# Attention in quarters of the array, its state updates one slot later, inside a feed-forward kernel

**Trace summary.** One profiled execution on the slowest core, in us unless ns is written; L12 is line 12 of the kernel. 1 busy time (PEld: TensorE's weight loads), 2 busy tenths in 40 slices (PEclk: granted clock), 3 DMA queues, 4 the chain that ended last, 5 costly groups with the idle time before them and its releaser, 6 DMA issues.

```text
span 917.4 us, 12938 instructions
## 1 busy us (share of the span) xinstructions
PE 902.8 (98%) x4954; PEld 760.0 (83%) x4954; DVE 504.2 (55%) x885; ACT 293.1 (32%) x535; POOL 65.6 (7%) x65
## 2 busy tenths in 40 slices
PE   8999999999999999999999999999999999999998
PEld 6889998878887888788888888888888888888886
DVE  6888875665655555564222364445445454454443
ACT  2443232223222222322244432322332323322322
POOL 7140000000000000000025420000000000000000
PEclk8999999999999999999999999999999999999999
DMA  7654322212111222310022220100200200200101
GB/s 225 193 161 142 93 72 67 70 48 83 48 48 48 83 55 52 91 39 9 9 73 100 104 69 1 40 30 1 69 1 1 69 0 1 70 1 1 34 1 35
DMA packets 50701, 53.62 MB, mean 58 GB/s; under 512 B 8784, under 2 KB 44368, under 8 KB 50640
## 3 DMA queue, kind: packets, MB, share of 16 engines
q1 hardware_dynamic: 47648, 39.69, 15.6%
q0 software_dynamic: 2304, 12.58, 3.8%
q10 hardware_dynamic: 688, 0.52, 0.2%
HBM read 38.62 MB, written 9.44 MB: 52 GB/s over the span
## 4 chain that ended last, share of the span: by engine, by line
PE 94%; DVE 3%; POOL 1%; issue 1%; DMA 1%; ACT 0%; SPq 0%; DVEq 0%; POOLq 0%
PE h_ps L925 14%; PE h_ps L927 14%; PE h_ps L926 14%; PE o_ps L942 14%; PE o_ps L941 14%; PE o_ps L940 14%; PE s_ps L858 3%; PE a_ps L898 3%; PE a_ps L889 2%; PE a_ps L875 2%; PE a_ps L865 1%; DVE q_k_decay L666 1%; POOL w_lo L463 1%; DMA q_k_decay<-qkd 0%; DVE running L643 0%
## 5 line engine op out<-in xcount | busy, mean ns | idle before, releaser
L775 DVE TENSOR_TENSOR g_lo<-g,g_hi 128x512 fp32r<-128x512 f32 (+1 forms) x208 | 135.0, 649 | 237.0 <-ACT g_hi L561 82.0
L925 PE MATMUL h_ps<-x_hi,w_hi 128*128 128x512 f32 (+1 forms) x624 | 238.0, 381 | 7.4 <-DVE x_lo L755 5.6
L927 PE MATMUL h_ps<-x_hi,w_lo 128*128 128x512 f32 (+1 forms) x624 | 232.8, 373 | 0.0
L942 PE MATMUL o_ps<-g_hi,w_lo 128*128 128x512 f32 (+1 forms) x624 | 232.7, 373 | 0.0
L926 PE MATMUL h_ps<-x_lo,w_hi 128*128 128x512 f32 (+1 forms) x624 | 232.6, 373 | 0.0
L941 PE MATMUL o_ps<-g_lo,w_hi 128*128 128x512 f32 (+1 forms) x624 | 232.6, 373 | 0.0
L940 PE MATMUL o_ps<-g_hi,w_hi 128*128 128x512 f32 (+1 forms) x624 | 232.6, 373 | 0.0
L549 ACT ACTIVATE g<-h_ps 128x512 f32<-128x512 f32 (+1 forms) x112 | 60.1, 537 | 261.1 <-PE h_ps L927 261.1
L925 PEld LDWEIGHTS h_ps<-x_hi,w_hi 128*128 128x128 f32 x624 | 117.4, 188 | 30.2 <-DVE x_lo L755 7.3
L941 PEld LDWEIGHTS o_ps<-g_lo,w_hi 128*128 128x128 f32 x624 | 117.5, 188 | 20.8
L940 PEld LDWEIGHTS o_ps<-g_hi,w_hi 128*128 128x128 f32 x624 | 117.5, 188 | 20.7
(11 more groups left out here) (79 smaller groups left out, 482.3 us busy)
## 6 DMA issues: line engine op xcount, KB each, us to landing
w_raw<-w_layers POOLq DMA_DIRECT2D x16, 768.0 KB, 4.8
q_k_decay<-qkd SPq DMA_DIRECT2D x32, 224.0 KB, 4.1
x_raw<-x_mid SPq DMA_DIRECT2D x6, 768.0 KB, 5.9
x_mid<-y_out SPq DMA_DIRECT2D x5, 768.0 KB, 4.3
q_k_decay<-qkd SPq DMA_DIRECT2D x16, 227.5 KB, 3.2
q_k_decay<-qkd SPq DMA_DIRECT2D x32, 112.0 KB, 2.6
x_raw<-y_pair SPq DMA_DIRECT2D x68, 48.0 KB, 2.0
v_t<-v_pairs SPq DMA_DIRECT2D x16, 192.0 KB, 4.3
```

What stands on the lines that cost most here:

```text
L775: nc.vector.tensor_tensor(g_lo[:, j % G_SLOTS, 0:n], g[:, s, 0:n], g_hi[:, j % G_SLOTS, 0:n].bitcast(F32), ALU.subtract).then_inc(g_lo_rea ...
L925: mm(ps, w_hi[:, m, cols], x_hi[:, blk % 2, k, 0:n], start=(k == 0), stop=False)
L927: last = mm(ps, w_lo[:, m, cols], x_hi[:, blk % 2, k, 0:n], start=False, stop=(k == KT - 1))
L942: last = mm(ps, w_lo[:, m, cols], g_hi[:, s, 0:n], start=False, stop=(m == STEPS - 1))
```

**Timings so far.**

- median of three runs: 919.87 us (917.97 to 920.75)
- the profiled execution: 919.15 us, its span 917.4 us
- TensorE busy in matmuls: 902.8 us (98%), 4954 records
- VectorE busy: 504.2 us (55%)
- ScalarE busy: 293.1 us (32%)
- GpSimd busy: 65.6 us (7%)
- mean granted TensorE clock: 0.996 of full speed

**Reference program.**

```python
for t in range(S):
    state = alpha[:, :, t, :, None] * state + einsum('bhd,bhe->bhde', k[:, :, t], v[:, :, t])
    y[:, :, t] = einsum('bhd,bhde->bhe', q[:, :, t], state)
x = y.transpose(0, 2, 1, 3).reshape(B * S, H * D)
h = x @ moe_w_in;   x = maximum(0.01 * h, h) @ moe_w_out
h = x @ moe2_w_in;  out = where(h > 0, h, exp(minimum(h, 0)) - 1) @ moe2_w_out
```

**Modification.** Scores are computed for each half of 64 tokens of a chunk apart, so that all of a job's score, update and value products have at most 64 rows and 64 columns of weights and name one of four quarters of the array (by head and by half). Scores take half of their banks, and updates and results the other half. The state is carried from half to half, in more steps on VectorE, with one head's columns per row instead of a block-diagonal of both. The multiplication by a head mask is gone. The state's share has two groups of products, the second behind a wait on the first. A job's updates move to the slot after its scores, behind the first product; jobs from the ninth on start one slot earlier. The transposes are done for every chunk. Job 1's result, copied and moved in two parts by pair before, is copied by half, one half on VectorE. Masks and copies of the results are cut to match.

```diff
@@ -93,7 +94,7 @@
             if d - 2 < len(EARLY_SLOTS):
                 JOB_SLOT[d] = EARLY_SLOTS[d - 2]
             else:
-                JOB_SLOT[d] = STEPS * (blk - 1) + SPACING * (i - 1)
+                JOB_SLOT[d] = STEPS * (blk - 1) + SPACING * (i - 1) - 1
     FIRST_JOBS = 2 * FIRST_LAYER[0]
     SLOT_JOB = {slot: d for d, slot in JOB_SLOT.items()}
@@ -103,6 +104,8 @@
         near = d >= 2 + len(EARLY_SLOTS) and d + 1 in JOB_SLOT
         ATTEND_AT[JOB_SLOT[d + 1] if near else slot + 2] = d
     ATTEND_SLOT = {d: slot for slot, d in ATTEND_AT.items()}
+    STATES_AT = {slot + 1: d for slot, d in SLOT_JOB.items()}
+    assert all(slot < ATTEND_SLOT[d] for slot, d in STATES_AT.items())
     assert FIRST_JOBS == 2
...
         def banks(d):
-            if d == 1:
-                return o_ps[0], o_ps[1], o_ps[2]
-            return s_ps[0], s_ps[1], a_ps
-        def scores_of(d):
-            return scores if d % 2 == 0 else part
+            return (o_ps[0], o_ps[1]) if d == 1 else (s_ps[0], s_ps[1])
+        def turned_bank(d):
+            return o_ps[2] if d == 1 else a_ps
+        def update_banks(d):
+            if d < FIRST_JOBS:
+                return ((h_ps[0], h_ps[1]), (a_ps, o_ps[2]))[d]
+            return banks(d)
+        def updates_of(d, half):
+            return update_banks(d)[half][0:ROWS, HQ:HQ + GROUPS * DH].rearrange("p (u c e) -> p u c e", u=2, c=UNIT)
+        def result_of(d, half):
+            return banks(d)[half][0:ROWS, HQ:2 * HQ].rearrange("p (i t) -> p i t", i=GROUPS)
+        def y_half(d, half):
+            return y_pair[:, d % 2, :].rearrange("p (i h t) -> p i h t", i=GROUPS, h=2)[:, :, half, :]
+        def scores_of(d, head):
+            return (scores if d % 2 == 0 else part)[:, head, 0:HQ]
+        def attends_with_next(d):
+            return d in ATTEND_SLOT and ATTEND_SLOT[d] == JOB_SLOT.get(d + 1)
         def last_unit(d):
             return place(d)[1] == PER_BATCH - 1
-        def turned_groups(d):
-            return [(u, c) for u in range(2) for c in range(UNIT) if not (last_unit(d) and c == UNIT - 1)]
+        def seen_later(d, c, half):
+            return not (last_unit(d) and c == UNIT - 1 and half)
+        def sees_state(d, c, half):
+            return place(d)[1] > 0 or c > 0 or half > 0
         def joined_after(d):
@@ -304,7 +329,7 @@
         def steps_after(d):
-            return sum((2, 4, 3)[place(e)[1]] for e in range(d + 1))
+            return sum((5, 6, 5)[place(e)[1]] for e in range(d + 1))
...
@@ -695,19 +697,21 @@
             def mask_scores(d):
                 dve.wait_ge(scores_ready, d + 1)
+                if d >= FIRST_JOBS:
+                    dve.wait_ge(y_copied, d)
                 wait(dve, y_ready, d - 1)
-                allowed = causal[:].unsqueeze(1).to_broadcast([P, GROUPS, P])
+                allowed = causal[:].unsqueeze(1).to_broadcast([P, GROUPS, HALF])
                 for head in range(2):
-                    nc.vector.copy_predicated(scores_of(d)[:, head, :].rearrange("p (g t) -> p g t", g=GROUPS), allowed,
-                                              banks(d)[head][:, 0:QK].rearrange("p (g t) -> p g t", g=GROUPS)
+                    nc.vector.copy_predicated(scores_of(d, head).rearrange("p (g t) -> p g t", g=GROUPS), allowed,
+                                              banks(d)[head][:, 0:HQ].rearrange("p (g t) -> p g t", g=GROUPS)
                                               ).then_inc(scores_masked, 1)
             def carry_state(d):
                 s, u0 = place(d)[1], pairs_of(d)
-                updates = banks(d)[2][0:ROWS, 0:GROUPS * 2 * DH].rearrange("p (u c h e) -> p u c h e", u=2, c=UNIT, h=2)
-                now = state[:, u0:u0 + 2, :].rearrange("p u (h e) -> p u h e", h=2)
-                kept = head_decay[:, d % 2].rearrange("p (u c) h -> p u c h", u=2)
+                now = state[:, u0:u0 + 2, :]
+                kept = chunk_decay[:, d % 2].rearrange("p (u c) -> p u c", u=2)
                 def stepped(instruction):
                     nonlocal steps_done
@@ -716,25 +720,29 @@
                     dve.wait_ge(state_steps, steps_done)
-                def seen(c):
-                    return state_in[:, :, c, :].rearrange("p u (h e) -> p u h e", h=2)[:, :, :, 0:DH]
+                def seen(c, half):
+                    return state_in[:, half, :, c, 0:DH]
                 def decayed(c):
-                    return kept[:, :, c, :].unsqueeze(3).to_broadcast([ROWS, 2, 2, DH])
+                    return kept[:, :, c].unsqueeze(2).to_broadcast([ROWS, 2, DH])
                 dve.wait_ge(updates_ready, d + 1)
-                dve.wait_ge(heads_decayed, d + 1)
+                dve.wait_ge(decays_joined, joined_after(d))
                 wait(dve, y_ready, d)
-                if s == 0:
-                    stepped(nc.vector.tensor_tensor(seen(1), updates[:, :, 0], decayed(1), ALU.mult))
-                else:
-                    stepped(nc.vector.tensor_tensor(seen(0), now, decayed(0), ALU.mult))
-                    stepped(nc.vector.tensor_tensor(now, seen(0), updates[:, :, 0], ALU.add))
-                    stepped(nc.vector.tensor_tensor(seen(1), now, decayed(1), ALU.mult))
-                if not last_unit(d):
-                    stepped(nc.vector.tensor_tensor(now, seen(1), updates[:, :, 1], ALU.add))
+                for c in range(UNIT):
+                    if sees_state(d, c, 0):
+                        stepped(nc.vector.tensor_tensor(seen(c, 0), now, decayed(c), ALU.mult))
+                        stepped(nc.vector.tensor_tensor(seen(c, 1), seen(c, 0), updates_of(d, 0)[:, :, c], ALU.add))
+                    else:
+                        stepped(nc.vector.tensor_copy(seen(c, 1), updates_of(d, 0)[:, :, c]))
+                    if seen_later(d, c, 1):
+                        stepped(nc.vector.tensor_tensor(now, seen(c, 1), updates_of(d, 1)[:, :, c], ALU.add))
                 assert steps_done == steps_after(d)
+            def copy_other_half(d):
+                dve.wait_ge(y_ready, d + 1)
+                nc.vector.tensor_copy(y_half(d, 1), result_of(d, 1)).then_inc(other_half_copied, 1)
...
                     make_low(slot + 1)
-                if slot - 1 in SLOT_JOB:
-                    carry_state(SLOT_JOB[slot - 1])
+                if slot in STATES_AT:
+                    carry_state(STATES_AT[slot])
                 if slot + 1 in SLOT_JOB and SLOT_JOB[slot + 1] > 2:
                     scale(SLOT_JOB[slot + 1])
                 for m in DVE_LOWS.get(slot, ()):
...
@@ -843,69 +845,101 @@
             def score(d):
-                a, qt, kt = banks(d)[2], q_of(d), k_of(d)
+                qt, kt = q_of(d), k_of(d)
                 pe.wait_ge(prepared, prepared_after(d))
-                if d > 1:
+                if d >= FIRST_JOBS:
                     pe.wait_ge(scores_masked, 2 * d)
-                if d == 2:
-                    pe.wait_ge(y_copied, 2)
+                    if not attends_with_next(d - 1):
+                        pe.wait_ge(y_copied, d)
                 for i in range(GROUPS):
-                    cols = slice(i * P, (i + 1) * P)
-                    for head in range(2):
-                        rows = slice(head * ROW_B, head * ROW_B + DH)
-                        last = mm(banks(d)[head][:, cols], kt[rows, cols], qt[rows, cols], start=True, stop=True)
+                    for half in range(2):
+                        cols = slice(i * P + half * HALF, i * P + (half + 1) * HALF)
+                        for head in range(2):
+                            rows = slice(head * ROW_B, head * ROW_B + DH)
+                            last = mm(banks(d)[head][half * HALF:(half + 1) * HALF, i * HALF:(i + 1) * HALF],
+                                      kt[rows, cols], qt[rows, cols], start=True, stop=True)
                 last.then_inc(scores_ready, 1)
-                if d > 1:
-                    pe.wait_ge(y_copied, d)
-                for u, c in turned_groups(d):
-                    i = u * UNIT + c
-                    last = nc.tensor.transpose(a[:, i * ROWS:(i + 1) * ROWS], kt[:, i * P:(i + 1) * P], ident[:])
+                if d >= FIRST_JOBS:
+                    pe.wait_ge(turn_copied, d)
+                for i in range(GROUPS):
+                    last = nc.tensor.transpose(turned_bank(d)[:, i * ROWS:(i + 1) * ROWS], kt[:, i * P:(i + 1) * P],
+                                               ident[:])
                 last.then_inc(turned, 1)
             def update_states(d):
-                a = banks(d)[2]
                 pe.wait_ge(turn_copied, d + 1)
                 pe.wait_ge(v_loaded[d % NB], load_count(d, 1))
-                for u, c in turned_groups(d):
-                    i = u * UNIT + c
-                    cols = slice(i * 2 * DH, (i + 1) * 2 * DH)
-                    last = mm(a[0:ROWS, cols], k_turned[:, i * ROWS:(i + 1) * ROWS], v_t[:, d % NB, cols],
```

(157 more changed lines are left out.)

**Forecast.** The prediction took TensorE to bound the kernel, busy for 902.8 of 917.4 us. Saving 11 us over 22 jobs, less 4 us for longer stalls, it forecast 913 us, range 902 to 931, with chance 0.53 of faster.

**Outcome.** New time over old: 0.9919, so faster.

The changed kernel takes 913.76 us (median of seven runs, 908.68 to 914.93) against 920.64 us for the kernel before (seven runs, 917.97 to 920.91). The ratio is 0.9919, with an interval of 0.9894 to 0.9944. Two of the seven runs lie at 908.68 and 909.27 us, with a mean granted clock of 0.992 and 0.994, the other five between 913.00 and 914.93 us, with 0.988 to 0.990.

A forecast was written before the change was run, and what follows sets the result against it.

The forecast's parts named there:

- Smaller products: Attention jobs inside the feed-forward: a middle job falls from 4.28 to 3.57 us, mean saving 0.50 us, 11 us for 22.
- the state's share: In a middle job on TensorE: 32 records at an estimated 30 ns each, as only two quarters work at a time.
- Values and scores: In a middle job on TensorE: estimated at 18 ns a record, 32 records each, as were the updates.
- Four quarters overlap: TensorE's 64-column records: 55 ns needed alone, about 14 ns each with four quarters at once; 18 ns was estimated.
- Stalls of the six early jobs: One 256-column product follows their updates, while the state takes five or six dependent steps, not two to four: 4 us added.
- The strongest way to the other side: 68 small products replacing 28 may be bound by weight loads or issue: 30 ns a record, about 938 us; slower had 0.35.

**Why the prediction came out right, and which of its terms did not.**

The forecast was 913 us, 902 to 931; the kernel takes 913.76 us. The main cause of the measured gain, though, was not in the forecast: it is the place of the jobs, the pieces of attention between the feed-forward's slots. The first layer's later jobs stand one slot earlier, and so VectorE splits the input of three new blocks a slot before TensorE needs it, where it made TensorE wait 1.6 us and lose 1.9 us in all each time. With this one line put into the old kernel, and nothing else, it took 914.17 us against 919.32 (ratio 0.9941); with the line taken out of the change, it took 927.11 us, slower than the kernel before, since the rest of the change makes those waits twice as long. With the line in, the other terms together nearly cancel. That the forecast lies within 1 us of the time is luck.

- **Smaller products, reckoned at 0.50 us a job and 11 us for 22 jobs.** The mechanism was right. A full job, one in the middle of a sequence, held TensorE for 3.39 us in place of 4.28, and with the slower product behind its updates it saves about 0.7 us; 0.71 was forecast. But 16 later jobs together saved 5.85 us, 0.37 each: 0.7 in the middle of a sequence, 0.3 at its start and 0.15 at its end, where the forecast's terms give 0.71, 0.52 and 0.28. The mis-sized term is the state's share: 30 ns a record was assumed with two quarters at work, and it measured 42 ns (1.34/32), 1.34 us where the old products took 0.88. Values and scores came out better than assumed (13 and 15 ns against 18), the updates at 19; in a full job this made up for it. A job at the start of a sequence skipped half of the state's share before and now skips a quarter, so that its share went from 0.44 to 1.14 us. A job at the end skipped half of its updates before and now skips a quarter, at 25 ns a record (0.59/24).
- **Four quarters overlap.** With the values' products reordered so that neighbours share a quarter, their part took 1.25 us instead of 0.43 and the kernel 930.07 us, in one run. The overlap is what carries these products, as far as that order shows it: it also keeps 16 records in a row on one bank, where the bank changed after every four, and no run separates the two.
- **Stalls of the six early jobs, reckoned at 4 us.** The mechanism was right and the size too high. TensorE waited ahead of the state's share in all six, 0.65 us in two and some 0.36 us in four, 2.7 us in all, where it had waited 0.77 us once before: 2.0 us more. From the first slot to slot 30 the change lost 2.4 us in the profiled pair, but an estimated 1.7 us of that is the low clock (0.57 for 4 us) behind a wait of 1.79 us for the low part of a weight. The kernel before had a like wait (1.5 us) and no low clock behind it. With the updates put back ahead of the first product the stalls went, 1.9 us of waits for the masks came in their place, and the kernel took 908.17 us; but in that run the wait for the weight had gone too, and the order itself is worth 1.3 us up to slot 22, set against two runs that were also without it.
- **The start, not reckoned at all: 3.7 us in the profiled pair.** The state's first multiply reads two tensors in on-chip memory, where the old one read the update from the accumulator. It stood from 14.42 to 17.61 us behind GpSimd's subtractions, TensorE idled 1.96 us, and the granted clock stayed at 0.51 from 20 to 31 us, where it had been 1.00 before. With GpSimd held back, the multiply took 0.26 us, the first slot came 1.2 us after that of the kernel before, and the kernel took 909.83 us. The 3.7 us are not all the change's: in another execution of the same early code, with no hold-back, the multiply waited for one subtraction only (0.92 us) and the first slot came 2.1 us after, and two executions of the old early code lie 1.8 us apart there. The Trainium skill, "SBUF — State Buffer", section "SBUF: two separate sides", states that VectorE with two such inputs and GpSimd take a shared port by exclusive lock, so that the later one waits for the whole instruction; the 3.19 us against 0.27 us agree, though here the multiply waited for two subtractions in a row.
- **The three waits at block starts, not reckoned: -5.7 us.** The forecast put the earlier slot at nothing. The list of TensorE's waits before had 5.6 us for the low part of the input, 4.8 of them at these three starts, and was not followed to what the earlier slot does to it.

In the two traces the sum is 3.74 + 2.39 - 5.85 - 5.68 = -5.40 us. The forecast's two terms, smaller products and early stalls, came to -7 us and measured -3.5 (2.39 - 5.85); the two that it lacked came to -1.9 (3.74 - 5.68). In this pair the second two made up for half of what the first two had too much. By the medians the change gains 6.9 us, and executions of the same early code lie up to 4.8 us apart by slot 22, so an agreement within 1 us says nothing for the terms.

The strongest way to the other side, that 68 small products would be bound by issue or weight loads at 30 ns a record, did not occur where four quarters work (13 to 19 ns in a full job). The state's share, which uses two in turn, came at 42 ns, for a reason that no run shows.

Left open: why the state's share is no closer than 42 ns, since its order, its two quarters and the wait between its groups were not varied (neighbours in it name different quarters and different banks, and yet are no closer than the 39 ns of the reordered values); why one GpSimd subtraction takes 3.51 us in the profiles of both kernels and of two of the experiments, and 1.81 us in the other three; and what makes the early part vary. With the jobs on their old slots, the change's early code is the same up to slot 22. That execution lay 4.77 us ahead of the profiled one of the change there (+1.16 against +5.93 us), with that subtraction at 1.81 us, a granted clock of 0.70 in place of 0.51 from 20 to 31 us and 1.00 in place of 0.57 from 68 to 72 us.

**What to carry to other kernels.**

Before costing a rewritten part by its own rows, follow each wait in the list of waits to the instruction that ends it, and ask whether the change moves that instruction: here a shift of one slot alone gave 5.15 us of a gain of 6.9, and the rewrite without it was slower than before. Small products came 13 to 19 ns apart where neighbours in program order went round all four quarters of the array; runs of one quarter (39 ns) and two quarters in turn (42 ns) did not pay in this way. Before an edit near the start is credited with a few us, look how far two executions of the same code lie apart there. When a VectorE operation changes from one on-chip input plus an accumulator to two on-chip inputs, look for GpSimd work at the same time.

**What the runs showed of the hardware.**

Plain float32 records of 64 columns came 13 ns apart in four quarters, 39 ns apart in runs of one quarter, and 42 ns in the state's share of two. The Trainium skill, "TensorEngine Tiling (Array Packing)", section "Performance Considerations", gives a matmul an overhead of about 60 cycles, an estimated 25 ns at 2.4 GHz; if each record counts as a matmul, the 13 ns between them show that over four quarters no such floor adds up. Counted by product, of two records each, the distance is 27 ns, which does not tell.

In the chain of waits the first 512-column product after the updates in quarters took 0.43 us, its neighbours 0.23; before, 0.26 and 0.23. That the change of array shape is the reason was not tested.

A wait can cost more than itself: behind a wait of 3.25 us, with the jobs of the change on their old slots, the granted clock was 0.50 for some 3 us, and the first product there took 0.79 us, against 0.50 behind a wait of 1.60 us in the kernel before.
